# Last chunk of a recurrence written out behind its loop, in a fused attention and mixture kernel

### What is the reference?

```python
# recurrence: B, H, S, D = 4, 8, 768, 48
for t in range(S):
    kt, vt, rt = k[:, :, t], v[:, :, t], r[:, :, t]
    cur = einsum('bhd,bhe->bhde', u[None] * kt, vt)
    y[:, :, t] = einsum('bhd,bhde->bhe', rt, state + cur)
    state = w[None, :, :, None] * state + einsum('bhd,bhe->bhde', kt, vt)
x = y.transpose(0, 2, 1, 3).reshape(3072, 384)
# slot mixture: 8 experts with 4 slots each, width 1024
logits = x @ phi                                  # 3072 x 32
slot_input = softmax(logits, axis=0).T @ x
slot_out[e] = relu(slot_input[e] @ w1[e]) @ w2[e]
x = softmax(logits, axis=1) @ slot_out
# dense layer of width 2048
out = relu(x @ w_in) ** 2 @ w_out
```

### What was edited?

The loop of TensorE now runs over five chunks. The sixth is written out behind it: its first three units by `chunk` with a flag that leaves out the two turns of keys, the fourth by hand. There the scores of a next unit are left out, the products within the unit come ahead of the turning of the output before and of the products with the state, and a part of the logits is put between `output_front` and `output_back`. The fourth unit waits for `ya_done` and `yb_done` of the third before its first products. Counts on semaphores that stood for the work left out go down with it, on SyncE, ScalarE and VectorE.

```diff
--- before.py
+++ after.py
@@ -395,7 +395,8 @@
                 if e == W2_EARLY:
                     sp.wait_ge(q_done, UNITS)
                 elif e == W2_EARLY + 1:
-                    sp.wait_ge(kt_mm, UNITS + 2)
+                    sp.wait_ge(kt_mm, UNITS)
+                    sp.wait_ge(inc_mm, UNITS)
                 elif e == W2_EARLY + 2:
                     sp.wait_ge(y_mm, UNITS)
                 for half in range(2):
@@ -547,7 +548,7 @@
                 n = HP * c + hp
                 sc.wait_ge(kt_mm, n + 1)
                 nc.scalar.activation(keys[hp % 2][0:PAIR], turn_ps[0:PAIR, :].rearrange("p (b t) -> p b t", t=P),
-                                     ACT.Copy).then_inc(kt_done, 2 if isinstance(c, int) and n == UNITS - 1 else 1)
+                                     ACT.Copy).then_inc(kt_done, 1)
 
             def copy_x(n, hp):
                 sc.wait_ge(x_mm, n + 2)
@@ -847,7 +848,7 @@
             chunk(CH - 1, False)
 
             ve.wait_ge(masked, UNITS + LEAD - 1)
-            ve.wait_ge(score_mm, UNITS + 1)
+            ve.wait_ge(score_mm, UNITS)
             nc.vector.memset(wide[0][:, :], 0.0).then_inc(wide_clear, 1)
             copy_yb(UNITS - 1, HP - 1)
             ve.wait_ge(lg_mm, CH + 1)
@@ -1020,13 +1021,13 @@
                 return nc.tensor.matmul(into_y(j, h ^ (b % 2), b), state, queries[head_rows(h), hp // 2, hp % 2, b, j],
                                         start=False, stop=False, skip_group_check=True)
 
-            def output_front(hp):
-
-
+            def output_within(hp):
                 for b in range(B):
                     for x in range(2):
                         within(hp, 1, b, x)
                         within(hp, 0, b, x)
+
+            def output_front(hp):
                 for b in range(B):
                     from_state(hp, 0, b, 0)
                     last = from_state(hp, 1, b, 1)
@@ -1053,10 +1054,8 @@
                                                 x_sb[:, b, cols], start=True, stop=True)
                     last.then_inc(gather_mm, 1)
 
-            def chunk(w, chunk_values):
-
-
-                for hp in range(HP):
+            def chunk(w, chunk_values, last):
+                for hp in range(HP - 1 if last else HP):
                     pe.wait_ge(const_step, IDENT)
                     pe.wait_ge(end_done, w + hp)
                     pe.wait_ge(vals_in[hp], chunk_values)
@@ -1076,6 +1075,7 @@
                     pe.wait_ge(const_step, IDENT)
                     pe.wait_ge(b_done, w + hp)
                     pe.wait_ge(ya_done, w + hp)
+                    output_within(hp)
                     output_front(hp)
 
                     if hp == 0:
@@ -1084,8 +1084,9 @@
                         pe.wait_ge(p_done, w)
                         pe.wait_ge(end_done, w + hp + 1)
                         nc.tensor.transpose(spare_b[:, 0:P], p_sb[:, :], ident[:, :]).then_inc(turn_mm, 1)
-                    pe.wait_ge(k_done, w + hp)
-                    turn_keys((hp + 2) % HP)
+                    if not (last and hp + 2 >= HP):
+                        pe.wait_ge(k_done, w + hp)
+                        turn_keys((hp + 2) % HP)
                     if hp == 2:
                         nc.tensor.transpose(spare_a[:, 0:P], lg_sb[:, :], ident[:, :]).then_inc(logits_mm, 1)
                     pe.wait_ge(y_front, w + hp)
@@ -1115,19 +1116,36 @@
             pe.wait_ge(const_step, SWAP)
             pe.wait_ge(phi_in, 4 * 16)
             pe.wait_ge(x_cleared, 3)
-            with pe.Fori(LEAD, LEAD + UNITS, HP) as w:
+            with pe.Fori(LEAD, LEAD + UNITS - HP, HP) as w:
                 for hp in range(1, HP + 1):
                     pe.to_reg(w + hp)
                 pe.to_reg(4 * w)
-                chunk(w, 4 * w)
-
-            slot_logits(range(HP - 1))
+                chunk(w, 4 * w, False)
+
+            w, hp = LEAD + UNITS - HP, HP - 1
+            chunk(w, 4 * w, True)
+
+            pe.wait_ge(end_done, w + hp)
+            pe.wait_ge(vals_in[hp], 4 * w)
+            pe.wait_ge(logits_done, w)
+            unit_state(hp)
+            pe.wait_ge(masked, w + hp)
+            pe.wait_ge(ya_done, w + hp)
+            pe.wait_ge(yb_done, UNITS - 1)
+            output_within(hp)
+            turn_x(hp - 1)
+            pe.wait_ge(b_done, w + hp)
+            output_front(hp)
+            slot_logits(range(1))
+            pe.wait_ge(y_front, w + hp)
+            output_back(hp)
+            slot_logits(range(1, HP - 1))
             pe.wait_ge(ya_done, UNITS + LEAD)
             pe.wait_ge(yb_done, UNITS)
             slot_logits(range(HP - 1, HP)).then_inc(lg_mm, 1)
             turn_x(HP - 1)
             pe.wait_ge(peak_step, 3 * CH - 1)
-            pe.wait_ge(kt_done, UNITS + 1 + LEAD - 2)
+            pe.wait_ge(kt_done, UNITS + LEAD - 2)
             nc.tensor.matmul(turn_ps[0:1, 0:P], NEW_PEAK, ident[:, 0:P], start=True, stop=True).then_inc(top_mm, 1)
             pe.wait_ge(p_done, HP * CH + LEAD)
             nc.tensor.transpose(spare_b[:, 0:P], p_sb[:, :], ident[:, :]).then_inc(turn_mm, 1)
```

### Where does the old version spend its time?

How to read it: one execution, slowest core, us unless ns; L and a number is a source line. 1 busy time by engine, 2 the same in 40 slices (tenths; PEclk the granted TensorE clock), 3 DMA queues, 4 the chain that set the end, 5 groups by cost and what they waited for, 6 DMA issues and landing times.

```text
span 386.5 us, 13059 instructions
## 1 busy us (share of the span) xinstructions
PE 366.0 (95%) x5256; PEld 326.8 (85%) x5256; DVE 243.9 (63%) x445; ACT 203.5 (53%) x388; POOL 58.5 (15%) x81
## 2 busy tenths in 40 slices
PE   1698999999998999999999999999999999999996
PEld 1587888888886135799999999999999999999996
DVE  7645777767774812688875557665656575566662
ACT  3644566666552112787655556555655555565552
POOL 6635445555400300000000000000000000000000
PEclk9999999999999799999999999999999999999999
DMA  5827999999967699400020002000200020002002
GB/s 125 254 68 207 313 337 327 331 332 350 379 257 257 245 412 398 158 3 1 2 81 0 3 0 83 0 0 0 81 0 0 0 81 0 0 0 81 2 0 81
DMA packets 21781, 50.72 MB, mean 131 GB/s; under 512 B 3776, under 2 KB 14784, under 8 KB 21376
## 3 DMA queue, kind: packets, MB, share of 16 engines
q1 hardware_dynamic: 20928, 50.34, 37.9%
q10 hardware_dynamic: 832, 0.10, 0.2%
HBM read 45.71 MB, written 4.72 MB: 130 GB/s over the span
## 4 chain that ended last, share of the span: by engine, by line
PE 92%; DVE 2%; issue 2%; SPq 2%; DMA 1%; POOL 1%; DVEq 0%; ACT 0%
PE out_ps L1253 50%; PE score_ps L988 6%; PE h_ps L1235 6%; PE wide L1167 3%; PE turn_ps L979 3%; PE y_ps L1020 3%; PE inc_ps L998 3%; PE y_ps L1015 3%; PE wide L1189 3%; PE x_ps L1006 2%; PE inc_ps L1045 2%; PE out_ps L1272 2%; PE inc_ps L1052 1%; DMA keys_in<-in_rkv_n 1%; SPq L341 1%
## 5 line engine op out<-in xcount | busy, mean ns | idle before, releaser
L1253 PE MATMUL out_ps<-w_lo,act_hi 128*128 128x384 f32 x372 | 125.0, 336 | 0.0
L1253 PE MATMUL out_ps<-w_hi,act_hi 128*128 128x384 f32 x372 | 124.6, 335 | 0.0
L1253 PE MATMUL out_ps<-w_hi,act_lo 128*128 128x384 f32 x372 | 124.3, 334 | 0.0
L947 DVE TENSOR_TENSOR act<-relu_h 128x512 f32<-128x512 f32 x96 | 66.4, 692 | 71.9 <-ACT relu_h L695 71.9
L695 ACT ACTIVATE relu_h<-h_ps 128x512 f32<-128x512 f32 x96 | 57.5, 599 | 87.5 <-PE h_ps L1235 87.5
L1253 PEld LDWEIGHTS out_ps<-w_lo,act_hi 128*128 128x128 f32 x372 | 69.8, 188 | 3.8
L1253 PEld LDWEIGHTS out_ps<-w_hi,act_lo 128*128 128x128 f32 x372 | 69.9, 188 | 0.0
L1253 PEld LDWEIGHTS out_ps<-w_hi,act_hi 128*128 128x128 f32 x372 | 69.8, 188 | 0.0
L952 DVE TENSOR_TENSOR act_lo<-act,act_hi 128x512 fp32r<-128x512 f32 x96 | 66.5, 692 | 4.6 <-ACT act_hi L698 1.0
L698 ACT ACTIVATE act_hi<-relu_h 128x512 fp32r<-128x512 f32 x96 | 60.8, 633 | 3.8
L1235 PE MATMUL h_ps<-mix_t,gin 128*128 (+1 forms) x96 | 37.2, 391 | 0.1
(11 more groups left out here) (173 smaller groups left out, 429.1 us busy)
## 6 DMA issues: line engine op xcount, KB each, us to landing
w_sb<-in_w SPq DMA_DIRECT2D x16, 768.0 KB, 6.3
w_room<-in_w SPq DMA_DIRECT2D x8, 768.0 KB, 8.5
rows_t<-in_rk_t SPq DMA_DIRECT2D x48, 96.0 KB, 4.8
vals<-in_rkv_n SPq DMA_DIRECT2D x24, 192.0 KB, 4.2
keys_in<-in_rkv_n SPq DMA_DIRECT2D x22, 192.0 KB, 5.3
out_dram<-y_sb SPq DMA_DIRECT2D x5, 768.0 KB, 3.5
w_early<-in_w SPq DMA_DIRECT2D x4, 768.0 KB, 8.3
w_w<-in_w SPq DMA_DIRECT2D x4, 768.0 KB, 6.4
```

The source lines that it names most:

```text
L947: nc.vector.tensor_tensor(act[f % 2][:, :], relu_h[f % 2][:, :], relu_h[f % 2][:, :], ALU.mult).then_inc(act_done, 1)
L1253: last = nc.tensor.matmul(out_ps[t][:, 0:DM], a[f % 4][:, tok], w[:, f], start=(f == 0 and i == 0), stop=(f == NF - 1 and i == 2))
```

### What were the times without the change?

| | before |
|---|---|
| median of the timed runs | 388.05 us (386.82 to 390.49) |
| profiled execution: its own time, its span | 388.25 us, 386.5 us |
| mean granted TensorE clock | 0.991 |
| PE busy | 366.0 us (95%) |
| DVE busy | 243.9 us (63%) |
| ACT busy | 203.5 us (53%) |
| POOL busy | 58.5 us (15%) |

### What was predicted before the run?

The prediction took TensorE to bound the kernel where the change acts, so savings there come through one for one: 388.05 - 1.65 (work saved) + 0.5 (late code) = 386.9 us, range 384.9 to 389.2.

### Did it help?

Slower: a run takes 1.1% more time than it did.

The changed kernel takes 392.32 us (median of six runs, 390.0 to 395.12) against 388.24 us (386.82 to 390.49) for the kernel before (six runs, with the three above). The ratio is 1.011, 95% interval 1.0067 to 1.0152: it is slower by about 4 us.

The account below looks back on a forecast made before the run.

Parts of the forecast that it names:

- 1.65 us saved on TensorE: Last chunk on TensorE: 2.05 us of removed keys and scores, less about 0.25 and 0.15 us of exposed copies.
- 0.5 us lost to the second copy of the code: Last chunk written out behind the loop: its code, met first while DMA engines are busy, arrives late, costing 0.5 us.
- gap of 1.34 us in the loop's first pass: Loop's first pass: TensorE waited 1.34 us for nothing the profile shows, read as a late arrival of code.
- rival of three such gaps: Written-out chunk: fresh code late more than once, three gaps of 1.34 us against 1.65 us gained, 390.4 us; no separate chance.
- about a microsecond either way: Thin stretch at the recurrence's end: clock again at 0.50 after it, an earlier start changing this by about a microsecond.
- two uncovered copies: Last unit: the third unit's output copy shows some 0.25 us, the last copy behind half the logits perhaps 0.15 us.

### Why was the prediction wrong?

The prediction said 386.9 us: 1.65 us saved on TensorE, 0.5 us lost to the second copy of the code. The kernel got slower by 4.1 us, or 1.1%, an outcome that was given a chance of 0.04.

- **The main cause: the second copy of the loop's code reaches TensorE late.** With the last chunk merely written out behind the loop, no work removed and nothing reordered, the kernel took 393.06 us against 387.78 us. That is 5.3 us, against the 4.1 us that the changed kernel lost at first and the 6.7 us that it lost on the chip of this run (394.49 us). In the profiled execution of the changed kernel TensorE stood still for 2.07 us and then 0.65 us, 512 instructions or two 16 KB blocks of code apart; with the copy alone it stood still four times, for 3.8 us in all, and went on each time 1.4 us after a 16 KB packet of code had ended.
- **The long first standstill is the fetch meeting the loads of weights.** With the weight loads held back, the fetch moved 2.3 us earlier and this standstill vanished; with four loads moved to the chunk's second half it vanished too, and one of 3.39 us stood at a later boundary. The shorter, later ones need no loads: the 0.65 us came with idle DMA engines, and 0.37 us were left at that place with the loads held back.
- **The step that failed** was the pricing of the fresh code at 0.5 us, where the standstills took 2.7 us in the fastest execution. The prediction had seen a gap of 1.34 us in the loop's first pass and named late code as its cause, and its rival of three such gaps gave 390.4 us; but it took the repeat for less than one gap, at a moment when the DMA engines were busy at a share of about 1.0. The rival had the right mechanism, and was still short by 2 us.
- **What the prediction sized at about a microsecond either way**, and at the experts alone, is the clock. In one profiled execution of the changed kernel it was at half for 3.4 us behind the first standstill, and the work from there to the end of the gathering took 4.95 us, against 2.96 us over quiet engines. But this does not always come: behind first standstills of 2.25 us (the same kernel again) and 2.02 us (the copy alone) the clock stayed full and that work took 3.35 and 3.36 us; in these two the 6.8 us at half clock stood at the experts, as in the kernel before. Over the timed runs the changed kernel had the lower mean clock, 0.990 and 0.987 in the medians of its six and four runs against 0.995 in seven runs of the kernel before. By an estimate from these, 0.005 and 0.008 of 388 us, the clock took some 2 to 3 us. At an equal mean clock of 0.991 the changed kernel took 391.16 and 392.0 us (on two chips) and the kernel before 388.8 to 389.0, so 2 to 3 us of the loss are there whatever the clock did. Why the clock fell more often was not tested. With the last two chunks written out, and with the loads moved onto a later fetch, half clock lasted 17 us in all from the first gap on.
- **The gain was sized too large.** 1.65 us were expected; with quiet engines and a full clock, in one execution of each kernel, the stretch from the last chunk's start to the experts fell from 22.81 to 22.20 us, by 0.6 us, with one standstill of 0.37 us still in it. Over half of that, 0.33 us, came in the chunk's first unit, where no work was removed: a pause of 0.27 us at each turn of the loop is gone, which the prediction didn't count. Of the 0.58 us of a turn of keys in the third unit only 0.20 us came through. In the last unit 1.47 us of removed work gave 0.08 us, since the standstill, waits and slower pieces in the new order took the rest. The estimate of 0.40 us for two uncovered copies counted only the waits.
- The profiled stretch adds up: 23.14 us before; 0.61 less for the change; 2.07 + 0.65 - 0.37 = 2.35 more in gaps than over quiet engines; 4.95 - 2.96 = 1.99 for the work behind the first gap; 0.33 less for two small products that in the kernel before ran at half clock (1.77 us for 1.44). That gives 26.54 us, and 26.69 were measured.
- What stays open: whether the removed work makes the changed kernel faster than the bare copy. The stretch was 1.1 and 1.7 us shorter in two profiled executions, the whole times (394.49 and 393.06 us on one chip) don't show it.

### What carries over to other kernels?

Writing out one pass of a long loop is not free when its code was already on the engine: look for instruction packets in the DMA view and ask what else moves when they come. Here TensorE went through 256 instructions in about 4 us, which left little slack for a fetch over quiet engines and none for one behind weight loads, and a standstill of 2 us cost as much again in the one execution where half clock followed. Work at the end of a chain is worth its length only where it covered no wait and where what remains doesn't run slower for it; read that from the order of what remains, not from the duration of what is removed.

### What did the runs show of the hardware?

- TensorE kept the code of a loop of five 16 KB blocks: five packets in the first pass, and none in the three to five passes that followed, in every profiled execution. This agrees with the 128 KiB that the Trainium skill (Runtime: NRT & Kernel Launch, Instruction fetch mechanics) states for TensorE.
- With quiet engines the four packets of the copy moved at 106.11, 110.28, 114.31 and 117.89 us, 3.6 to 4.2 us apart, each taking under 1 us. TensorE went on 1.36 us after the third had ended (115.27 to 116.63). In this execution, even without other transfers, the fetch only just kept pace with these small matmuls.
- A standstill can go with half clock (1.2 GHz) and need not. The clock stayed full behind standstills of 2.02 and 2.25 us and fell to half for 3.4 us behind one of 2.07 us; with standstills of 2.2 to 2.8 us in two written-out chunks it was at half for 3.4 to 6.8 us each time, and with one of 3.39 us for 17.1 us. The 17.1 us came where the thin stretch of the softmax followed soon after the gap; that this is the reason was not tested.
